# Seven of sixteen weight preparations later, and the second output weights split on chip in the second MLP

**Profiler page.** One profiled execution on the slowest core, in us unless ns is written; L12 is line 12 of the kernel. 1 busy time (PEld: TensorE's weight loads), 2 busy tenths in 40 slices (PEclk: granted clock), 3 DMA queues, 4 the chain that ended last, 5 costly groups with the idle time before them and its releaser, 6 DMA issues. The chain is left out here.

```text
span 926.6 us, 16382 instructions
## 1 busy us (share of the span) xinstructions
PE 860.4 (93%) x6249; PEld 781.6 (84%) x6249; DVE 562.2 (61%) x884; ACT 432.3 (47%) x1051; POOL 313.2 (34%) x327
## 2 busy tenths in 40 slices
PE   8999989989997918599899999999999999999998
PEld 6899988889987817588799888889889898989986
DVE  6754545445452624368756667668876769676763
ACT  6644444334332402234434465546564647564643
POOL 6789223432443259899996100000000000000000
PEclk9999999999998969799999999999999999999999
DMA  9980388359625334545344568444465444454401
GB/s 322 326 210 25 109 241 221 88 159 251 177 80 177 108 114 134 184 148 182 126 159 148 199 221 292 152 120 119 115 187 187 115 122 116 137 159 126 124 1 69
DMA packets 100462, 144.83 MB, mean 156 GB/s; under 512 B 6304, under 2 KB 52512, under 8 KB 100384
## 3 DMA queue, kind: packets, MB, share of 16 engines
q1 hardware_dynamic: 97648, 134.60, 45.9%
q0 software_dynamic: 2736, 9.18, 5.4%
HBM read 111.25 MB, written 32.51 MB: 155 GB/s over the span
## 5 line engine op out<-in xcount | busy, mean ns | idle before, releaser
L1114 ACT ACTIVATE hid<-ps 128x384 f32<-128x384 f32 (+1 forms) x160 | 70.7, 442 | 202.0 <-PE ps L951 201.9
L951 PE MATMUL ps<-x7h,wr 128*128 128x384 f32 x672 | 145.4, 337 | 3.1 <-DVE hid L1504 1.6
L951 PEld LDWEIGHTS ps<-x7h,wr 128*128 128x128 f32 x672 | 121.4, 188 | 19.9 <-ACT hid L1114 2.6
L1504 DVE TENSOR_TENSOR hid<-ps,hid 128x384 f32<-128x384 f32 (+1 forms) x120 | 60.0, 501 | 100.8 <-PE ps L951 100.8
L979 PE MATMUL ps<-w_hi,g2l 128*128 128x512 f32 x288 | 114.1, 396 | 0.0
L979 PE MATMUL ps<-w_lo,g2h 128*128 128x512 f32 x288 | 113.7, 395 | 0.0
L979 PE MATMUL ps<-w_hi,g2h 128*128 128x512 f32 x288 | 112.0, 389 | 0.0
L1065 ACT ACTIVATE ps<-ps,stats 128x64 f32<-128x64 f32 (+1 forms) x196 | 55.2, 352 | 91.2 <-DVE stats L1368 91.2
L855 PE MATMUL ps<-xh,wi_hi 128*128 128x384 f32 (+1 forms) x256 | 83.3, 326 | 4.7 <-DVE gl L1493 4.2
L951 PE MATMUL ps<-x7l,wr 128*128 128x384 f32 x336 | 85.8, 336 | 0.0
L884 PE MATMUL ps<-gh,wo_hi 128*128 128x384 f32 (+1 forms) x256 | 82.5, 322 | 2.4 <-DVE stage L1589 2.4
(11 more groups left out here) (166 smaller groups left out, 2021.8 us busy)
## 6 DMA issues: line engine op xcount, KB each, us to landing
wr<-w_seven SPq DMA_DIRECT2D x168, 256.0 KB, 2.6
w_seven<-prep SPq DMA_DIRECT2D x32, 448.0 KB, 4.6
qk<-qkx_in SPq DMA_DIRECT2D x20, 512.0 KB, 5.4
raw<-w_in_in SPq DMA_DIRECT2D x16, 512.0 KB, 4.1
w_split<-x SPq DMA_DIRECT2D x16, 512.0 KB, 3.5
qkd<-qkf_in POOLq DMA_DIRECT2D x9, 640.0 KB, 7.8
vb<-vx_in SPq DMA_DIRECT2D x20, 256.0 KB, 5.4
xr<-y_between SPq DMA_DIRECT2D x6, 768.0 KB, 5.7
```

The source lines that it names most:

```text
L951: mm = MM(ps[:, bank, 0:HN if w < WINDOWS1 else N2], weights_of(hl, kc), xx[:, kc, :], start=(i in (0, 1, 3) and n == 0), stop=(n == 3 * H ...
L1114: nc.scalar.activation(dst, ps[:, 7 if which == 2 else 6, 0:n], ACT.Copy).then_inc(copied, 1)
L1504: nc.vector.tensor_tensor(dst, ps[:, 6 if which == 1 else 7, 0:n], dst, ALU.add).then_inc(added, 1)
```

**Old kernel.**

| what | value |
|---|---|
| time, median of 3 runs | 930.32 us (927.41 to 1063.78) |
| time of the profiled execution, and its span | 928.45 us, 926.6 us |
| busy: PE, DVE, ACT, POOL | 860.4, 562.2, 432.3, 313.2 us |
| PE busy in 275 to 324 us, granted clock | 39.59 of 49 us, 0.93 |
| the same in 324 to 347 us | 3.25 of 23 us, 0.66 |
| the same in 347 to 372 us | 20.08 of 25 us, 0.91 |
| the same in 372 to 395 us | 14.41 of 23 us, 0.70 |
| the same in 395 to 420 us | 24.95 of 25 us, 1.00 |
| end of the last gather of attention on DVE (L1452) | 311.5 us |
| end of the windows of the first MLP | about 537 us |
| POOL busy in 395 to 445 us, and in 560 us to the end | 47.5 of 50 us, 0 us |
| ACT and DVE busy in 560 to 620 us | 32.21 and 39.70 of 60 us |

**Computes.**

```python
def sm_attn(qq, kk, vv):                 # both attentions: B, H, S, D = 4, 8, 576, 64
    s = scale * qq @ kk.T;  a = exp(s - max(s));  return (a / (sum(a) + 1e-9)) @ vv
# attention over means of four tokens, repeated four times, plus attention in a band |i - j| < 4
x = repeat(sm_attn(mean4(q), mean4(k), mean4(v)), 4) + banded_attn(q, k, v)
x = transpose and reshape to (2304, 512)
# first MLP: w_in (512, 2048), w_out (2048, 512)
h = x @ w_in;   x = (h - tanh(h)) @ w_out
# second MLP, weights of its own, same shapes
h = x @ w2_in;  out = (h * cos(h)) @ w2_out      # float32
```

**Modification.**

- Of the 16 weight preparations nine stay beside the attention (at other units). Seven move into windows 0, 2, 3, 5, 6, 8 and 9 of the first MLP, in another buffer (`dead_x`), ahead of the sums of weights of the same window. There their store writes eight groups (one of them unused) instead of seven, so the array in memory has eight.
- The split of w2_out on GpSimd, its store and its reload in split form are gone. The raw w2_out is loaded into the place of the high and low parts, and split in 16 pieces in the first seven windows of the second MLP: high parts by ScalarE, low parts by VectorE.
- SyncE: the prepared sums of a unit are stored in the next unit, the load for the next preparation stands ahead of the values' load, and the store of the first MLP's fourth tile stands in window 0 instead of window 1. The two loads of `raw` wait for nine stored preparations, not sixteen.
- The places of some attention units among the matmuls shift by one or two; a few steps on ScalarE and VectorE in the last window of a turn change places; the rows of the fifth item go into the free part of `x` in halves.

```diff
@@ -155,14 +155,16 @@
 WINDOWS = TURNS * NP
 WINDOWS1 = TURNS1 * NP
 
-WEIGHTS_OF = (0, 2, 3, 4, 5, 6, 1)
+WEIGHTS_OF = (1, 3, 4, 5, 6, 7, 2)
 RINGW = 11
 UNITS2 = 2 * N2 // P
 PREPS = 2 * NP
 
 STORE_AT = {(1, 4): (0,), (1, 5): (1, 2), (1, 6): (3,), (2, 0): (4, 5)}
 
-PREP_AT = {u: k for k, u in enumerate((10, 11, 12, 14, 15, 16, 17, 18, 20, 21, 22, 23, 24, 25, 26, 27))}
+
+PREP_AT = {u: k for k, u in enumerate((14, 15, 16, 17, 18, 22, 23, 24, 25))}
+PREP_IN = {w: len(PREP_AT) + i for i, w in enumerate((0, 2, 3, 5, 6, 8, 9))}
 LAST = 3
 SIDE_FIRST = KC * LAST
 
...
@@ -450,6 +448,10 @@
 
             return KC * (STEPS + e) + j + 1
 
+        def w2_pieces(w):
+
+            return range(0, 4) if w == 0 else range(2 * w + 2, 2 * w + 4) if w < NP - 1 else ()
+
         def out2_bank(j):
             return (4, 5, 0, 1, 2, 3)[j]
 
...
@@ -492,14 +498,16 @@
         def start_of(u):
 
             n = u - FIRST
-            return 5 * n - 2 + max(0, min(n - 7, 5)) + (n >= 20) + (n >= 21)
+            if n < 7:
+                return 5 * n - 2
+            return (33, 39, 45, 51, 57, 65, 70, 74, 79, 83, 88, 92, 98, 104, 110)[n - 7]
 
         def beside(u):
 
             return FIRST < u < NU and slots_of(u)[2] == 2
 
         def mix_at(u):
-            return start_of(u + 1) if beside(u + 1) else start_of(u) + 4
+            return start_of(u + 1) if beside(u + 1) else start_of(u) + 4 if u + 1 == NU else start_of(u + 1) - 1
 
         SCORES_AT = {start_of(u): u for u in range(FIRST + 1, NU)}
         TRANSPOSE_AT = {mix_at(u) - 1: u for u in range(FIRST, NU)}
@@ -545,18 +553,7 @@
 
             def load_w2o(n):
                 sp.wait_ge(o_done, after(o1_count(2 * NP * (TURNS1 - 1) + 4 * n + 3, KC - 1)))
-                for hl, dst in enumerate((w2_lo[n], w2_hi[n])):
-                    sp.dma_start(dst[:, :, :], w2o[4 * n:4 * n + 4, :, hl, :].rearrange("c p n -> p c n")).then_inc(w2o_ld[n], 16)
-
-            def load_out(c):
-
-                if c >= 2:
-                    sp.wait_ge(out_stored[c % 2], 16 * (c // 2))
-                sp.dma_start(prep_out(c)[:, 0, :], w2_out[c * P:(c + 1) * P, :]).then_inc(out_ld[c % 2], 16)
-
-            def store_out_split(c):
-                sp.wait_ge(out_split, after(2 * c + 2))
-                sp.dma_start(w2o[c], prep_out(c)).then_inc(out_stored[c % 2], 16)
+                sp.dma_start(w2_raw[n][:, :, :], w2_out[n * 512:(n + 1) * 512, :].rearrange("(c p) n -> p c n", p=P)).then_inc(w2o_ld[n], 16)
 
             def load_raw(v):
 
@@ -574,24 +571,40 @@
...
+            def prep_signals(k):
+
+                return 32 * k + 32 * max(0, k - len(PREP_AT))
+
             def load_prep(k):
 
                 p, kc = k // 2, k % 2
-                sp.wait_ge(prep_stored, 32 * k)
-                sp.dma_start(prep[:, 0:4, :].rearrange("p (h f) n -> p h (f n)", h=2),
-                             w2_in[:, 2 * p * P:2 * (p + 1) * P].rearrange("(h c p) n -> c p h n", h=2, p=P)[kc]).then_inc(prep_ld, 16)
+                sp.wait_ge(prep_stored, prep_signals(k))
+                if k == len(PREP_AT):
+                    sp.wait_ge(x1l_done, after(GROUPS7))
+                raws = prep[:, 0:4, :].rearrange("p (h f) n -> p h (f n)", h=2) if k < len(PREP_AT) else \
+                    dead_x[:, 0, :].rearrange("p (h z) -> p h z", h=2)
+                sp.dma_start(raws, w2_in[:, 2 * p * P:2 * (p + 1) * P].rearrange("(h c p) n -> c p h n", h=2, p=P)[kc]).then_inc(prep_ld, 16)
 
             def store_prep(k):
                 p, kc = k // 2, k % 2
                 sp.wait_ge(prep_split, after(k + 1))
-                for hl, first in enumerate((8, 1)):
-                    sp.dma_start(w2s[p, :, :, hl, kc, :].rearrange("g p n -> p g n"),
-                                 prep[:, first:first + GROUPS7, :]).then_inc(prep_stored, 16)
+                for hl in range(2):
+                    if k < len(PREP_AT):
+                        sp.dma_start(w2s[p, 1:, :, hl, kc, :].rearrange("g p n -> p g n"),
+                                     prep[:, 8 - 7 * hl:15 - 7 * hl, :]).then_inc(prep_stored, 16)
+                    else:
+                        for z in range(2):
+                            sp.dma_start(w2s[p, 4 * z:4 * z + 4, :, hl, kc, :].rearrange("g p n -> p g n"),
+                                         dead_x[:, 2 - 2 * hl + z, :].rearrange("p (g n) -> p g n", n=P)).then_inc(prep_stored, 16)
 
             def load_x2(t):
 
...
@@ -651,11 +665,13 @@
                     store_y(next_store)
                     next_store += 1
                 more = u in LBUF and later_local(u) is not None
-                prepared = PREP_AT.get(u)
+                prepared, before = PREP_AT.get(u), PREP_AT.get(u - 1)
                 if more:
                     load_qk(later_local(u))
-                if prepared is not None and prepared > 0:
-                    store_prep(prepared - 1)
+                if before is not None:
+                    store_prep(before)
+                if prepared is not None:
+                    load_prep(prepared)
                 if more:
                     load_v(later_local(u))
                 if u == FIRST + 1:
@@ -670,36 +686,26 @@
                     if u == LAST_POOLED[b] + 2:
                         load_first_of_four(b + 1)
                         load_first_values(b + 1)
-                if prepared is not None:
-                    load_prep(prepared)
-            store_prep(PREPS - 1)
             sp.wait_ge(gathered, after(NU))
-            sp.wait_ge(prep_stored, 32 * PREPS)
+            sp.wait_ge(prep_stored, prep_signals(len(PREP_AT)))
             load_raw(0)
             load_raw(1)
-
-            sp.wait_ge(x1l_done, after(GROUPS7))
-            load_out(0)
-            load_out(1)
+            load_prep(len(PREP_AT))
             for w in range(WINDOWS1 - 2):
                 load_raw(w + 2)
-                if w < NP:
-                    for c in (2 * w, 2 * w + 1):
-                        store_out_split(c)
-                        if c + 2 < FC:
-                            load_out(c + 2)
-                if w == 1:
+                if w == 0:
                     store_y(next_store)
                     next_store += 1
                 if w == NP + 1:
                     store_y(next_store)
                     next_store += 1
-                    for i in range(2):
-                        sp.wait_ge(out_stored[i], 16 * FC // 2)
-                if w == NP + 2:
-                    load_x2(0)
+                if w in PREP_IN:
+                    store_prep(PREP_IN[w])
+                    if PREP_IN[w] + 1 < PREPS:
+                        load_prep(PREP_IN[w] + 1)
                 if w == NP + 3:
                     load_w2o(0)
+                    load_x2(0)
                 if w == NP + 5:
                     load_w2o(1)
 
@@ -961,7 +967,8 @@
                 if j == 0:
                     pe.wait_ge(g2h_done, after(e + 1))
                     if t == 0:
-                        pe.wait_ge(w2o_ld[c // 4], 32)
+                        pe.wait_ge(w2_hi_done, after(c + 1))
+                        pe.wait_ge(w2_lo_done, after(c + 1))
                 if first and t == 0:
                     if j < 2:
                         pe.wait_ge(gl_done, after(STEPS))
...
@@ -1195,13 +1202,21 @@
...
+            def w2_high(c):
+                sc.wait_ge(w2o_ld[c // 4], 16)
+                nc.scalar.activation(w2_hi[c // 4][:, c % 4, :], w2_raw[c // 4][:, c % 4, :], ACT.Copy).then_inc(w2_hi_done, 1)
...
@@ -1335,6 +1349,8 @@
                     x7_hi(t + 1, 4)
                 if w == 1:
                     evacuate_out(ITEMS - 1)
+                for c in w2_pieces(w):
+                    w2_high(c)
                 if t and p == 1:
                     evacuate_out2(t - 1, 0)
                     evacuate_out2(t - 1, 2)
...
@@ -1819,7 +1847,9 @@
             def prepare(k):
 
                 gp.wait_ge(prep_ld, 16 * (k + 1))
-                a21, a11, a22, a12, s2, s1, s3, s4 = (prep[:, i, :] for i in range(8))
+                early = k < len(PREP_AT)
+                a21, a11, a22, a12, s2, s1, s3, s4 = (prep[:, i, :] if early else dead_x[:, i // 4, i % 4 * P:(i % 4 + 1) * P] for i in range(8))
+                raws, highs = (prep[:, 1:8, :], prep[:, 8:, :]) if early else (dead_x[:, 0:2, :], dead_x[:, 2:4, :])
                 TT(s1, a21, a22, ALU.add).then_inc(prep_sum, 1)
                 TT(s3, a11, a21, ALU.subtract).then_inc(prep_sum, 1)
                 gp.wait_ge(prep_sum, after(5 * k + 1))
@@ -1827,17 +1857,9 @@
                 gp.wait_ge(prep_sum, after(5 * k + 3))
                 TT(s4, a12, s2, ALU.subtract).then_inc(prep_sum, 1)
                 gp.wait_ge(prep_sum, after(5 * k + 4))
-                nc.gpsimd.tensor_scalar(prep[:, 8:, :].bitcast(F32R), prep[:, 1:8, :], 1.0, 1.0, ALU.mult, ALU.mult).then_inc(prep_sum, 1)
```

(89 more changed lines are left out.)

**After the run.** Run time went down by 3.2%.

After takes 899.78 us (899.48 to 900.71) against 930.61 us in the same runs: ratio 0.9681, interval 0.9656 to 0.9707, faster by 3.2%. (The 930.61 us is the median of four executions, one of which took 1063.78 us; the ratio is taken without that one.) The time lies in the range, 4 us under the forecast of 904.

What follows compares the result with a forecast made beforehand. TensorE was taken to bound the kernel except between 275 and 395 us, where the change acts. The terms summed as 930 - 48 + 20 + 2 = 904 us, 8 times in 10 between 886 and 921 us.

Steps and rivals of the forecast that it cites:

- The 19.8 us hole before the third product vanishes: First window of the first MLP: raw loads go at 311.5 us, when the last gather ends, removing the 19.8 us hole.
- The 11.1 us wait in window 2 goes: ScalarE's wait for the fourth tile's store, behind stores of split w2_out: 11.1 of 12.7 us counted as removed.
- Most of the 6.1 us wait for the attention's load goes: TensorE's wait for the attention's load: most of 6.1 us removed by shorter waits in the queue.
- Some 8 us for the clock: Around the holes, where the clock was 0.66 to 0.91: some 8 us gained.
- 45 to 50 us, taken as 48: Gain from both holes, the attention's load and the clock together: 45 to 50 us, entered in the sum as 48.
- GpSimd gives 20 us back: First MLP's windows up to 11 go at GpSimd's pace, without a lead: about 20 us more of waits.
- the rival: SyncE's order delays each raw load, GpSimd idles, TensorE's clock falls: 45 us given back, about 930 us; no separate chance.
- The split of w2_out in the second MLP puts 2 us on the path: Seven windows of the second MLP: some 10 us more on ScalarE, 14 us on VectorE, 2 us on the path.

**Why the prediction was right.**

The main cause of the 30 us is that the last seven weight preparations no longer stand between the attention and the windows of the first MLP. With only that done to the kernel before (nine preparations, seven left out) it took 899.8 us instead of 929.6, and SyncE issued the loads of raw weights at 302.05 us instead of 336.32. After reaches the same 899.8 us although it does make the seven preparations. Against that run it is 15.8 us further ahead at the end of window 2, 11.9 of them because a second hole closes too, and gives 14.6 us back by window 11, where the preparations now are.

The terms below are read from the traces of before and after at the same points of the work: a step of the first MLP's tiles (56 of the 64 steps are done when attention is nearly at its end), or a window's last ScalarE copy.

- *The 19.8 us hole before the third product vanishes.* Right. SyncE held the loads of raw weights back until the sixteenth preparation was stored, at 336.3 us; now they go at 295.7 us. From step 56 of the tiles to the end of window 0 after takes 38.4 us, before 55.9: 17.5 us less.
- *The 11.1 us wait in window 2 goes, since the stores of split w2_out ahead of the fourth tile's store are gone.* Right, and a little small: from window 1 to window 2 after takes 9.9 us, before 23.6. With that store put back at its old place in the new kernel ScalarE waited for it only 2.7 us, where it had waited 12.6 us in the old one, and the time stayed at 900.2 us. In the old kernel the earlier place alone took the wait away too, but gave only 3 us (926.5), because GpSimd, which then still had two pieces of w2_out to split in each window, had been hidden behind the wait and now held TensorE up (8.7 us in five waits). The removal of that split frees both the queue and the engine.
- *Most of the 6.1 us wait for the attention's load goes, by shorter waits in the queue.* The wait goes, the reason was half right. From step 52 to step 56 after takes 13.4 us, before 21.4, and the old kernel with nine preparations also takes 13.4. The new order of SyncE's instructions is worth nothing measurable (900.4 us with the old one): it is that no preparation's store stands beside the last two attention units.
- *Some 8 us for the clock.* Not shown by itself: no run holds the clock and the holes apart. The granted clock over the span rose from 0.974 to 0.989, and in 275 to 310 us from 0.90 to 1.00.
- *These come to 45 to 50 us, taken as 48.* The terms named (19.8, 11.1, 6.1 and 8) add up to 45.0 us at most, so 48 is 3 us more than they give. Measured, after is 44.8 us ahead at the end of window 2. That this agrees is in part luck: the forecast had 6.1 us for the stretch up to step 56, and it gave 15.2. Of these, 8.0 are the missing preparations beside the last units, and 2.5 the new places of the attention units, which the forecast did not have: with the old places put back the kernel took 904.1 us, 4.4 us more, of which 2.5 had come by the end of attention. At the old place a unit's softmax stands ahead of the copy of a tile's output on VectorE, and TensorE waited 2.4 us for that copy. The other 5 us were not taken apart.
- *GpSimd gives 20 us back.* The mechanism was right, the size too large: 14.3 us, by the run with one addition in place of each moved preparation (885.5 us). By the trace a window with a preparation costs GpSimd 13.7 to 16.4 us, one without 6.8 to 8.7, and TensorE needs 10.5. GpSimd's own time was met: from its first moved preparation (319.43 us) to the end of the sums asked for in window 9 (450.9 us) it takes 131.5 us, where the forecast had 120 to 130. What was off is TensorE's side, put at 110 us against GpSimd's 130: 11 us a window from the first product on. In that run, in which no wait for GpSimd's sums is left, TensorE still took 138.0 us from the first product to the end of window 11, 6 us more than 12 windows of 11 us: it waits for copies and sums of ScalarE and VectorE as well (in after 5.6 us behind ScalarE copies in the first two windows). Time that TensorE spends so is not lost to GpSimd again. The loss falls on few windows: 6.5 us on window 5, 5 on window 11.
- *SyncE's chain of store, wait, load and raw load leaves GpSimd idle and ends the gain at 930 us* (the rival). It is there and small: 24.7 us of GpSimd's waits were for raw loads, but 17.5 of them before the first window, and with the chain kept and the arithmetic cut the 14 us came back.
- *The split of w2_out in the second MLP puts 2 us on the path.* About right: 1.2 us between its windows 0 and 3 (30.1 us ahead becomes 28.9), although ScalarE and VectorE each have 16 more instructions, which take 10 and 11 us.

Sum of the measured terms, by the points: 15.2 us before the end of attention, 17.5 in the hole, 13.7 in window 2, less 1.6 in window 1, 14.4 in windows 3 to 11 and 1.5 after: 28.9 us, the difference of the two spans. The forecast of 904 us came within 4 us because its errors partly cancel: the gain up to window 2 was put 3 us too high, and the loss to GpSimd 6 us too high. The 8 us for the clock made up for gains up to step 56 that the forecast had not seen.

**What to carry to other kernels.**

Follow a long idle stretch of the bounding engine back through the queue that issues its loads: a load can be late only because it stands behind unrelated work that shares a buffer with it, and moving part of that work past the hole is worth the hole, less what the work costs where it lands (here 14 us, against 17.5 in the hole and 8 in the attention). When one wait is removed, ask which engine was hidden behind it: here a wait of 11 us was worth 3 us while GpSimd was loaded. Work moved onto a side engine costs only where that engine has used up its lead: here on windows 5, 10 and 11, each time after two preparations in successive windows (2 and 3, 8 and 9), though the pair in windows 5 and 6 cost only 1 us. Wider gaps between them may cost less; no run tried it.

**What the runs showed of the hardware.**

In the moved preparations GpSimd's addition of 128x128 took 0.91 and 0.95 us where it ran beside a VectorE operation that reads two tiles of SBUF, and 0.46 us where it did not. Timeline of after, a preparation with such operations beside it, then one without:

```profile
344.47 0.76 DVE L1525 TENSOR_TENSOR fn<-hid,fn 128x512 f32<-128x512 f32 x1 [0.70 <-ACT fn L1131]
344.64 0.91 POOL L1853 TENSOR_TENSOR x<-x 128x128 f32<-128x128 f32 x1
345.52 0.46 POOL L1854 TENSOR_TENSOR x<-x 128x128 f32<-128x128 f32 x1
345.88 0.69 DVE L1525 TENSOR_TENSOR fn<-hid,fn 128x512 f32<-128x512 f32 x1 [0.65 <-ACT fn L1131]
345.94 0.95 POOL L1856 TENSOR_TENSOR x<-x 128x128 f32<-128x128 f32 x1
...
319.43 0.46 POOL L1853 TENSOR_TENSOR x<-x 128x128 f32<-128x128 f32 x1 [3.50 <-DMA x<-w_in_in]
319.85 0.46 POOL L1854 TENSOR_TENSOR x<-x 128x128 f32<-128x128 f32 x1
320.08 0.43 DVE L1520 TENSOR_TENSOR hid<-ps,hid 128x256 f32<-128x256 f32 x1 [3.27 <-PE ps L957]
320.26 0.46 POOL L1856 TENSOR_TENSOR x<-x 128x128 f32<-128x128 f32 x1
```

The addition of 128x128 takes 0.46 us at 319.43 and 0.91 us at 344.64, where VectorE had begun on `hid` and `fn` 0.17 us earlier and ended 0.32 us before it; beside the VectorE operation with an operand in PSUM (320.08) the additions keep their 0.46 us. The Trainium skill, page "SBUF — State Buffer", section "SBUF: two separate sides", says that VectorE and GpSimd share a pair of ports under an exclusive lock, which a VectorE operation with two SBUF inputs takes against a GpSimd operation that reads SBUF, and that the later one is blocked until the first ends. By that rule the trace agrees: the extra 0.45 us is near the 0.6 us for which VectorE's operation had yet to run. It cuts both ways: a VectorE subtraction of `fn` that takes 0.69 us elsewhere took 1.89 us at 323.54 us, where a GpSimd operation on two tiles of SBUF had 1.34 us still to run.

The granted clock fell after some waits of a few us. TensorE waited 3.84 us for GpSimd, up to 374.19 us in after. For the next 5 us the granted clock was 0.50, the lower of the levels 1.2 and 2.4 GHz, and then 1.00 again:

```profile
374.20:379.20 5.00, 5.00 (x18) 4.52 (x19) 0.00 (x0) 0.77 (x2) 3.59 (x5) 0.50 0.47 135
379.40:384.00 4.60, 4.60 (x30) 4.11 (x29) 1.82 (x3) 1.38 (x3) 4.44 (x6) 1.00 0.00 0
```

A pair of matmuls on 256 columns is 0.63 us long in the first stretch and 0.40 us in the second. With GpSimd relieved the wait and the drop are both absent (1.00 in 365 to 390 us). So a wait for GpSimd can cost more than its own length: window 5 took 6.5 us more than in before (17.0 against 10.5). It does not always: a wait of 1.63 us at 437 us left the clock at 1.00, and that window, 10, took 1.9 us more than in before.
